# Attention rebuilt around 32-query score tiles of both heads, one exponential per branch, in a fused attention and mixture-of-experts kernel

**Profiler page.** How to read it: one execution, slowest core, us unless ns; L and a number is a source line. 1 busy time by engine, 2 the same in 40 slices (tenths; PEclk the granted TensorE clock), 3 DMA queues, 4 the chain that set the end, 5 groups by cost and what they waited for, 6 DMA issues and landing times.

```text
span 921.1 us, 16050 instructions
## 1 busy us (share of the span) xinstructions
PE 852.1 (93%) x4845; PEld 727.6 (79%) x4846; DVE 506.0 (55%) x1039; ACT 429.7 (47%) x1186; POOL 210.7 (23%) x202
## 2 busy tenths in 40 slices
PE   5787888888999999999999999999699999999994
PEld 3566666667998998998988998998578888888883
DVE  6999999963665565555555555568762111111110
ACT  3777767773555345445445445466053222222221
POOL 2566767643121001001001002000311111111110
PEclk9999999987999999999999999999899999999998
DMA  5555555320100000000000000212060111111110
GB/s 114 145 150 141 146 141 144 95 56 25 47 23 35 1 1 35 0 0 10 24 0 0 34 0 0 90 60 69 35 229 35 46 46 37 42 46 46 38 42 13
DMA packets 88197, 51.57 MB, mean 56 GB/s; under 512 B 64480, under 2 KB 77280, under 8 KB 88160
## 3 DMA queue, kind: packets, MB, share of 16 engines
q1 hardware_dynamic: 85040, 41.16, 16.0%
q0 software_dynamic: 3120, 9.96, 3.2%
HBM read 41.67 MB, written 9.70 MB: 56 GB/s over the span
## 4 chain that ended last, share of the span: by engine, by line
PE 77%; DVE 13%; issue 4%; ACT 2%; SPq 1%; POOL 1%; DVEq 1%; DMA 0%; ACTq 0%; POOLq 0%
PE ps L1443 8%; PE ps L1445 8%; PE ps L1444 8%; PE ps L1333 7%; PE ps L1334 7%; PE ps L1335 7%; PE ps L1309 7%; PE ps L1308 7%; PE ps L1314 7%; DVE ssum L895 3%; DVE smax L885 3%; DVE kdz L870 2%; PE ps L1234 2%; PE ps L1466 2%; PE ps L1350 1%
## 5 line engine op out<-in xcount | busy, mean ns | idle before, releaser
L729 ACT ACTIVATE Eb<-ps 128x384 f32<-128x384 f32 x96 | 47.2, 492 | 145.9 <-PE ps L1314 145.7
L992 DVE TENSOR_SCALAR Tb<-Eb 128x384 f32<-128x384 f32 x96 | 35.4, 369 | 131.1 <-ACT Eb L729 131.1
L659 ACT ACTIVATE prob<-ps,nmax 96x111 f32<-96x111 f32 (+1 forms) x256 | 87.8, 356 | 26.5 <-DVE nmax L889 26.3
L1309 PE MATMUL ps<-xh,WA 128*128 128x384 f32 x288 | 98.5, 342 | 0.0
L1308 PE MATMUL ps<-xh,WA 128*128 128x384 f32 x288 | 97.8, 340 | 0.0
L562 POOL TENSOR_TENSOR xl<-xT,xh 128x384 fp32r<-128x384 f32 x24 | 26.8, 1145 | 280.3 <-ACT xh L701 280.3
L1333 PE MATMUL ps<-WA,gh 128*128 128x512 f32 x216 | 86.8, 402 | 0.2 <-DVE gl L943 0.2
L1335 PE MATMUL ps<-WA,gl 128*128 128x512 f32 x216 | 85.4, 395 | 0.0
L1334 PE MATMUL ps<-WA,gh 128*128 128x512 f32 x216 | 85.2, 394 | 0.0
L738 ACT ACTIVATE Rb<-Tb 128x384 f32<-128x384 f32 x96 | 50.4, 525 | 60.8 <-DVE Tb L994 60.8
L1174 DVE TENSOR_TENSOR hTl<-ps,hTh 128x1024 fp32r<-128x1024 f32 x19 | 23.3, 1224 | 97.6 <-ACT hTh L792 97.6
(11 more groups left out here) (218 smaller groups left out, 2009.1 us busy)
## 6 DMA issues: line engine op xcount, KB each, us to landing
wsraw<-in_moe_w_dram SPq DMA_DIRECT2D x32, 256.0 KB, 3.3
vwin<-in_v_dram SPq DMA_DIRECT2D x32, 166.5 KB
qraw<-in_q_dram SPq DMA_DIRECT2D x32, 144.0 KB, 3.0
kraw<-in_k_dram SPq DMA_DIRECT2D x32, 144.0 KB, 3.1
vdraw<-in_v_dram SPq DMA_DIRECT2D x32, 144.0 KB
y_rows<-yrow SPq DMA_DIRECT2D x6, 768.0 KB, 3.6
wraw<-in_moe_w_in_dram SPq DMA_DIRECT2D x12, 256.0 KB, 5.6
wraw<-in_moe_w_out_dram SPq DMA_DIRECT2D x12, 256.0 KB, 3.4
```

The source lines that it names most:

```text
L659: last = act.activation(prob[0:np_, a.s6, n * w:(n + 1) * w], ps[0:np_, o:o + w], ACT.Exp, scale=sc, bias=nmax[0:np_, a.s6, n:n + 1], accu ...
L1309: pe.matmul(dst, lo, xh[:, kk, :], start=False, stop=False)
```

**Starting point.**

| | us |
|---|---|
| time, median of 3 (lowest to highest) | 925.46 (923.11 to 927.7) |
| span of the profiled execution | 921.1 |
| TensorE matmul busy | 852.1 (93%) |
| VectorE busy | 506.0 (55%) |
| ScalarE busy | 429.7 (47%) |
| GpSimd busy | 210.7 (23%) |

**Reference program.**

```python
def sm_attn(qq, kk, vv):                    # softmax(scale * qq kk^T) vv
    s = scale * np.matmul(qq, kk.transpose(0, 1, 3, 2))
    s = s - np.max(s, axis=-1, keepdims=True)
    a = np.exp(s)
    return np.matmul(a / (np.sum(a, axis=-1, keepdims=True) + 1e-09), vv)

# q, k, v: (4, 8, 576, 64); factor = 4, scale = 1/8
q_d, k_d, v_d = (x.reshape(4, 8, 144, 4, 64).mean(axis=3) for x in (q, k, v))
out_up = np.repeat(sm_attn(q_d, k_d, v_d), 4, axis=2)          # pooled branch
mask = np.abs(pos[:, None] - pos[None, :]) < 4                 # local branch: 7 keys a query
scores = np.where(mask, scale * q k^T, -1e9)
out_local = softmax(scores) v
x = (out_up + out_local), as (2304, 512)
# then, unchanged: a dense feed-forward layer (512 -> 2048 -> 512) and
# a top-1 layer of 8 experts (512 -> 1024 -> 512) with routing on the chip
```

**Modification.**

- The unit is now a pair of heads; queries and keys are loaded and turned for two pairs at once, in chunks of 192 rows.
- Local scores: tiles of 32 queries of both heads (64 rows) against 41 keys. The queries, not the keys, carry the zeros. All 18 tiles of a pair lie in one PSUM bank, 128 x 369, over a mask that one product writes. Pooled scores are 96 x 432 in another bank.
- Softmax: VectorE subtracts the maximum while it moves the scores from PSUM to SBUF; one exponential per branch; sums by a reduction, with a last column of 1e-9 for the constant.
- The normalised local probabilities are written into 70-key windows, so that a value product is 128 x 128 for 64 queries of both heads. The final addition reads each head's half.
- Weight slabs are loaded into the place where their second part is to lie; the cast of the high part moves from VectorE to ScalarE, and the low part is written over the raw one.
- TensorE's order is a period per pair; the first two products of the dense layer stand ahead of the last period.

```diff
+    NCH, CH = 3, S // 3
+    ROW = CH // D
+    NSUB = CH // 32
+    SUB, LW = 32, 41
+    LT, KWIN = S // (2 * SUB), 70
+    OFF = (0, 29)
+    HI = FACT - 1
+    QB, NQB = 96, 2 * SD // 96
+    KD = SD // 2
+    GRP = 4
+    NY0, NY1 = 2 * SD, 2 * SD + P
...
+        ploc = alloc(att, "ploc", [P, LT, LW + 1])
+        pwin = alloc(att, "pwin", [P, 2, LT, KWIN])
+        ppool = alloc(att, "ppool", [QB, NQB, SD + 1])
+        pT = alloc(att, "pT", [KD, 2, GRP * P])
...
+        qz = alloc(att, "qz", [P, 2, 2, S // SUB, 2, SUB])
+        kT = alloc(att, "kT", [P, 2, 2, S])
+        qdz = alloc(att, "qdz", [P, 2, 2, 2 * SD])
+        kd = alloc(att, "kd", [P, 2, 2, SD])
...
+        TURN_BANK, PT_BANK, POOL_BANK, LOC_BANK = 2, 3, 5, 6
+        FIRST_TURN = ((5, 6, 7), (1, 2, 3))
+        SLAB_HI, SLAB_LO = 1, 2
+        SPLIT_X = 14
+        def turning(p):
+            g = p // 2 + 1
+            return (g, p % 2) if g < NQUAD else None
...
+            def load_raw(g, is_k):
+                raw, src = (kraw, k) if is_k else (qraw, q)
+                wait(sp, turned, 6 * g - 6 + 3 * is_k + 3 if g else 0)
+                for s in range(2):
+                    for h in range(2):
+                        sp.dma_start(raw[s * D:(s + 1) * D, :, :, h, :].rearrange("p c r d -> p (c r) d"),
+                                     rows_of(src, g, s, h)).then_inc(raw_in[is_k], 16)
...
+            for p in range(NPAIR):
+                if p:
+                    load_windows(p)
+                if p + 1 < NPAIR:
+                    load_pooled(p + 1)
+                if p < NWA:
+                    wait(sp, w_hi, p - 1)
+                    load_slab(p, raw_part(p, 0), raw_part(p, 1), wraw_in[p % 2])
+                if p // 2 + 2 < NQUAD:
+                    load_raw(p // 2 + 2, p % 2)
...
-            def normalise(a):
-                np_, n = (QD, 4) if a.kind == 0 else (QT, 6)
-                w = SD if a.kind == 0 else KW
-                pool.wait_ge(recip, a.u + 1)
-                pr = prob[0:np_, a.s6, 0:n * w].rearrange("p (n w) -> p n w", n=n)
-                pool.tensor_tensor(pr, pr, srec[0:np_, a.s6, 0:n].unsqueeze(2).to_broadcast([np_, n, w]),
-                                   ALU.mult).then_inc(normed, 1)
...
+            def normalise_local(p):
+                pool.wait_ge(loc_recip, p + 1)
+                wait(pool, probT, 4 * p - 4)
+                for e in range(2):
+                    if e:
+                        pool.wait_ge(vsum, p + 1)
+                        wait(pool, w_lo, min(p - SLAB_LO + 1, NWA))
+                    pr = slice(e * 2 * SUB, (e + 1) * 2 * SUB)
+                    last = pool.tensor_tensor(
+                        pwin[pr, p % 2, :, OFF[e]:OFF[e] + LW], ploc[pr, :, 0:LW],
+                        lrec[pr, p % 2, :].unsqueeze(2).to_broadcast([2 * SUB, LT, LW]), ALU.mult)
+                last.then_inc(loc_normed, 1)
+            def normalise_pooled(p):
+                pool.wait_ge(pool_recip, p + 1)
+                pool.wait_ge(loc_normed, p + 1)
+                pool.tensor_tensor(ppool[:, :, 0:SD], ppool[:, :, 0:SD],
+                                   prec[:, p % 2, :].unsqueeze(2).to_broadcast([QB, NQB, SD]), ALU.mult
+                                   ).then_inc(pool_normed, 1)
...
+            def period(p):
+                sum_v(p)
+                if 0 <= p - SLAB_LO < NWA:
+                    split_lo(p - SLAB_LO, raw_part(p - SLAB_LO, 0), raw_part(p - SLAB_LO, 1))
+                normalise_local(p)
+                normalise_pooled(p)
...
-            def exps(a):
-                np_, w, nt, stride, sc = ((QD, SD, 2, BANK, SCALE / (FACT * FACT)) if a.kind == 0
-                                          else (QT, KW, 3, TS, SCALE))
-                act.wait_ge(biased, a.u + 1)
-                wait(act, probT, a.u - 5)
-                wait(act, recip, a.u - 5)
-                for n in range(2 * nt):
-                    o = a.s2 * 2 * BANK + (n // 2) * stride + (n % 2) * w
-                    last = act.activation(prob[0:np_, a.s6, n * w:(n + 1) * w], ps[0:np_, o:o + w], ACT.Exp, scale=sc,
-                                          bias=nmax[0:np_, a.s6, n:n + 1], accum_out=ssum[0:np_, a.s6, n:n + 1])
-                last.then_inc(exped, 1)
...
+            def turned_copy(g, is_k, c, b):
+                act.wait_ge(turned, 6 * g + 3 * is_k + c + 1)
+                wait(act, pool_scored, 2 * g - 2)
+                src = bank(b, 2 * CH).rearrange("p (s n) -> p s n", s=2)
+                if is_k:
+                    last = act.copy(kT[:, g % 2, :, c * CH:(c + 1) * CH], src)
+                else:
+                    for h in range(2):
+                        last = act.copy(qz[h * D:(h + 1) * D, g % 2, :, c * NSUB:(c + 1) * NSUB, h, :],
+                                        src[h * D:(h + 1) * D].rearrange("p s (j i) -> p s j i", i=SUB))
+                last.then_inc(turned_out[is_k], 1)
...
+            def exp_local(p):
+                act.wait_ge(loc_shifted, p + 1)
+                act.activation(ploc[:, :, 0:LW], ploc[:, :, 0:LW], ACT.Exp, scale=SCALE).then_inc(loc_exped, 1)
+            def exp_pooled(p):
+                act.wait_ge(pool_shifted, p + 1)
+                act.activation(ppool[:, :, 0:SD], ppool[:, :, 0:SD], ACT.Exp, scale=SCALE / (FACT * FACT)
+                               ).then_inc(pool_exped, 1)
...
+            def copy_probT(p, n, rows, cols):
+                act.wait_ge(probT, 4 * p + n + 1)
+                wait(act, pv, 3 * p - 1 + n if n < 2 else 3 * p + 1)
+                act.copy(pT[0:rows, n % 2, 0:cols], ps[0:rows, (PT_BANK + n % 2) * BANK:(PT_BANK + n % 2) * BANK + cols]
                          ).then_inc(probT_out, 1)
...
+            def split_hi(j, src_in, src_out):
+                act.wait_ge(wraw_in[j % 2], 32 * (j // 2) + 32)
+                for which, src in enumerate((src_in, src_out)):
+                    last = act.copy(w_part(j, which, 0), src)
...
+            def period(p):
+                t = turning(p) if p < NPAIR else None
+                if p:
+                    copy_probT(p - 1, 0, KD, NY0)
+                    copy_probT(p - 1, 1, KD, NY1)
+                if t:
+                    turned_copy(*t, 0, TURN_BANK)
+                if p < NPAIR:
+                    exp_local(p)
+                if t:
+                    turned_copy(*t, 1, TURN_BANK)
+                if p:
+                    copy_od(p - 1)
+                    copy_probT(p - 1, 2, KWIN, GRP * P)
+                if t:
+                    turned_copy(*t, 2, TURN_BANK)
+                if p:
+                    copy_probT(p - 1, 3, KWIN, GRP * P)
+                if p < NPAIR:
+                    exp_pooled(p)
+                if 0 <= p - SLAB_HI < NWA:
+                    split_hi(p - SLAB_HI, raw_part(p - SLAB_HI, 0), raw_part(p - SLAB_HI, 1))
...
-            def maxima(a):
-                np_, n, sc = (QD, 4, SCALE / (FACT * FACT)) if a.kind == 0 else (QT, 6, SCALE)
-                dve.wait_ge(scored, a.u + 1)
-                mx = smax[0:np_, a.s6, 0:n]
-                dve.tensor_reduce(mx.rearrange("p (t h) -> p t h", h=2), scores_ap(a), AXX, ALU.max
-                                  ).then_inc(maxed, 1)
-                dve.wait_ge(maxed, a.u + 1)
-                wait(dve, exped, a.u - 5)
-                dve.tensor_scalar(nmax[0:np_, a.s6, 0:n], mx, -sc, None, ALU.mult).then_inc(biased, 1)
-            def invert_sums(a):
-                np_, n = (QD, 4) if a.kind == 0 else (QT, 6)
-                dve.wait_ge(exped, a.u + 1)
-                sm = ssum[0:np_, a.s6, 0:n]
-                dve.tensor_scalar(sm, sm, 1e-9, None, ALU.add).then_inc(summed_eps, 1)
-                dve.wait_ge(summed_eps, a.u + 1)
-                wait(dve, normed, a.u - 5)
-                dve.reciprocal(srec[0:np_, a.s6, 0:n], sm).then_inc(recip, 1)
...
+            def pool_turned(g, is_k, c):
+                dve.wait_ge(turned_out[is_k], 3 * g + c + 1)
+                wait(dve, pool_scored, 2 * g - 2)
+                lo, hi = c * CH, (c + 1) * CH
+                if is_k:
+                    dst, src = kd[:, g % 2, :, lo // FACT:hi // FACT], kT[:, g % 2, :, lo:hi]
+                else:
+                    dst = qdz[:, g % 2, :, 2 * lo // FACT:2 * hi // FACT]
+                    src = qz[:, g % 2, :, c * NSUB:(c + 1) * NSUB, :, :].rearrange("p s j h i -> p s (j h i)")
+                dve.tensor_reduce(dst, src.rearrange("p s (a r) -> p s a r", r=FACT), AXX, ALU.add
+                                  ).then_inc(pooled[is_k], 1)
...
+            def shift_local(p):
+                dve.wait_ge(loc_maxed, p + 1)
+                wait(dve, loc_normed, p)
+                dve.tensor_tensor(ploc[:, :, 0:LW], local_scores(),
+                                  lmax[:, p % 2, :].unsqueeze(2).to_broadcast([P, LT, LW]), ALU.subtract
+                                  ).then_inc(loc_shifted, 1)
...
```

(274 more changed lines are left out.)

460 lines of the change are left out of this document (143 added, 317 removed).

**Effect.**

| | before | after |
|---|---|---|
| time, median (lowest to highest), us | 925.63 (923.11 to 927.7) | 882.00 (881.79 to 883.46) |
| span of the profiled execution, us | 921.1 | 880.1 |
| busy TensorE, VectorE, ScalarE, GpSimd, us | 852.1, 506.0, 429.7, 210.7 | 826.9, 458.9, 382.3, 190.7 |

A forecast was written before the change was run, and what follows sets the result against it. The prediction took VectorE to bound the attention stage until about 197 us. Pace saves 24 us, the start costs 4, the end gains 11: together 31 us, so 894 us, range 874 to 916 us.

The forecast's parts named there:

- VectorE bounds the stage: Attention stage, until about 197 us: VectorE sets the time, busy 38.1 us of 40; a pair costs 11.5 us.
- the wait on GpSimd: VectorE's tiny additions to the sums, 764 ns each, too long for 6 columns, so probably waiting; the change removes them.
- The work of a pair in the new kernel: New attention pair: VectorE about 8.1 us (5,300 columns, 17 operations), TensorE 8.4, ScalarE about 7, GpSimd near 7.
- The pace: Attention pairs: four close engines in fixed order, 10.0 us a period; 16 times 1.5 us saves 24 us.
- The start: Before the first scores: two pairs must be loaded, turned and pooled first, costing 4 us more.
- The end of attention: First feed-forward product right behind the last scores, not 18 us later; some 7 us of drain follow: 11 us gained.
- The rival: Loops between TensorE, ScalarE and VectorE, one turning and one score bank a branch: 12.5 us period, about 935 us; slower 0.07.

**Why the prediction came out as it did.**

**Main cause.** Before, the pace of a pair of heads (11.5 us on average, 11.9 us in the stretch traced closely) was held by a loop through a transfer, not by the work of a full engine: GpSimd's pooled sums of v (2.0 us), then the issue of the next pooled rows into their only buffer, then some 8 us until those rows and the key windows (v rows for the local branch) issued behind them had landed, since the sums waited for both. The change gives the pooled rows a semaphore of their own. Doing only that in the old kernel took 16.7 us off (925.32 to 908.67 us), and tying the two again in the new kernel gave 927.99 us: the whole gain was gone. The tied new kernel is no exact mirror of the old one, since its windows are also issued behind q and k and the pair grows to 12.2 us on average; but the untied transfers are a condition for the gain, and by themselves 16.7 us of 43.6. The loop was only a little longer than what came next: without it the old kernel's pair took 10.8 us. The other 27 us or so come only on top of that. Of these, the order at the end of attention is about 5 us (with the last pair ahead of the dense layer's products the new kernel took 886.51 us). The rest, some 22 us by difference, lies in the pairs: by the traces the sixteen took 173.5 us with the old operations and the transfers apart, and 148.8 in the new kernel. It goes with the smaller and fewer operations and the shorter chain of stages, but which of them gave it is not shown: none was measured by itself.

**"VectorE bounds the stage": wrong.** The forecast took 38.1 busy us of 40 as work. A good part was waiting. The small additions to the sums (96 x 6 or 72 x 4 values) took 0.15 to 2.77 us each, 39.4 us for all 48, and long ones ended when GpSimd did: one on 96 x 6 values from 83.39 us took 2.75 us and ended at 86.14, GpSimd's two subtractions from 83.61 at 86.11. At the shortest time, 152 ns, all 48 would be some 7 us, so by this estimate some 32 us of the 39.4 were waiting. The Trainium skill ("SBUF — State Buffer", "Who interferes with whom") says that a `tensor_scalar` can need the port pair that VectorE shares with GpSimd, that the pair is an exclusive lock, and that on trn2 a `tensor_reduce` never needs it; the trace agrees with the first two. The forecast did suspect the wait on GpSimd, but counted it as time to be won. With the additions taken away the kernel took 924.20 us against 924.95, and the wait sat on the next such operation (2911 ns in place of 346). A busy share that holds waits does not say what sets the pace. Nor does the chain that ended last: in the old kernel it led through these additions (20% of it from 60 to 100 us), and only with them gone did it lead through the transfers of v.

**The work of a pair in the new kernel: right.** Forecast were 8.1 us on VectorE, 8.4 on TensorE, 7 each on ScalarE and GpSimd. Between 60 and 140 us a pair takes 9.3 us (scores at 58.8 and nine pairs later at 142.7) and the engines are busy 7.7, 8.6, 6.2 and 6.5 us of it (66.1, 74.1, 53.3 and 55.8 us of 80). ScalarE was taken 0.8 us too high.

**The pace: 10.0 us forecast, 9.3 measured.** This term was too small: 24 us saved against 34.8. TensorE, not VectorE, is now the fullest engine, and from 70.4 to 121.4 us six pairs took 8.5 us each, TensorE busy nearly throughout (48.6 us of the 51 from 71 us on). The 10.0 us had no working behind it but that four close engines in fixed order would lose something to each other. What is left of such loss lies in single pairs, the longest 14.1 us (44.8 to 58.8): there the chain that ended last leads through a cast on VectorE that took 2.72 us and ended with GpSimd, TensorE then waited 3.7 us, and from 53 to 59 us its granted clock was 0.50. What this wait costs in all was not measured.

**The start: 4 us more forecast, none measured.** The first scores came at 13.2 us against 13.0.

**The end of attention: 11 us forecast, 8.6 measured**, from the last scores to the dense layer's second products. The forecast gave all of it to the new order of TensorE's work; the order is about 5 us, and some 3.5 us are there without it. Behind this point, where the forecast had no change, some 2 us are lost.

**The rival, 935 us from loops between engines with single banks:** it did not come, but its kind is real: one more wait on the windows gave 927.99 us. The forecast looked for the loop among PSUM banks and missed the one through the transfers, which stood in the old kernel.

So the time lay in the range and the direction was right, but in part by luck. The new kernel's pace was built up from its own operations, which did not need the wrong reason for the old pace; but that sum holds only if no transfer loop is longer, and the forecast did not ask. With the v transfers tied, the same operations ran at 12.2 us a pair and the kernel took 927.99 us. The gain hung on a part of the change to which the forecast gave neither a word nor a term. The sizes missed both ways as well: pace and start together gave some 15 us more than forecast, the end of attention and what follows some 5 us less.

**What to carry to other kernels.**

An engine that is 95% busy need not be the bound: see first whether its operations have the length that their size calls for. Look for tiny operations that take near a microsecond, and then for who they wait for. Write down each loop "buffer read, next load issued, data landed, buffer read" with its times and compare its length with the pace of the stage; it can set the pace while the DMA engines are half idle (0.53 here). Do not let one semaphore stand for transfers that are needed at different times.

**What the runs showed of the hardware.**

- A wait for the port pair that VectorE shares with GpSimd moves and does not vanish: with 39.4 us of small additions taken away the kernel took 924.20 us in place of 924.95, not told from no change, and the next `tensor_scalar` grew eightfold (346 to 2911 ns). In the new kernel a single cast of 128 x 8 values took 2.72 us and ended (50.43 us) with GpSimd's two subtractions (50.41).
- Fewer, longer pieces for the same bytes of q and k (2304 bytes in place of 256, 87661 packets to 54892; the rows then stand in another order, so it is a timing only) took about 6 us off a kernel whose DMA share was near 1 (882.00 to 875.98 us).
- With the last pair ahead of the dense layer's products TensorE idled 2.2 us, and from 169 to 176 us its granted clock was 0.50, the lower of the two levels (1.2 of 2.4 GHz); the six turns that took 0.69 us took 1.18.
